# Attention scores by head and 64 tokens on four quarters of the TensorE array, and another order of the first unit

### Which function is being tuned?

```python
k_p = k.reshape(B, H, 72, 8, D).mean(axis=3)          # B, H, D = 8, 8, 64; 576 rows
v_p = v.reshape(B, H, 72, 8, D).mean(axis=3)
scores = matmul(q, k_p^T) / sqrt(D)
attn = exp(scores - max(scores)); attn /= (sum(attn) + 1e-09)
x = matmul(attn, v_p)                                 # as 4608 x 512
h = x @ w_in1                                         # 512 -> 2048
x = where(h >= 1, h, where(h <= -1, 0, (h + 1)**2 / 4)) @ w_out1
h = x @ w_in2
y = (h - tanh(h)) @ w_out2
```

### What was edited?

The scores are no longer made for two heads at once against zero-padded keys, but by head and by 64 tokens: 64 rows of one head's `q` against 64 rows of `k_sum`, 72 columns, into 64 partitions of one of two banks (even heads in one, odd heads in the other). `k_diag`, its clearing and its copies (`place_k`) go; `k_sum` gets two slots. In the first unit the chunk `FUSED` has its subtraction and exponential in one ScalarE operation per head, with the row sum accumulated; the value tails are loaded and summed ahead of the values; VectorE's splits of the values move behind the last reciprocal; pairs 2 and 3 of the transposed probabilities use `g_hi` and `g_lo`, so there are four slots; banks are handed out anew, and the filler products are fewer.

```diff
+def halves(n, c):
+    return [(h * DH, DH, n - 1 if c * P + h * DH < SHIFT * n else n) for h in range(P // DH)]
...
-            def scores(n, k):
-                c, g = divmod(k, GROUPS)
...
-                for row, rows, b in chunks(n)[c]:
-                    for e in range(2):
-                        p = 2 * g + e
-                        last = nc.tensor.matmul(score_bank(n, k)[row:row + rows, e * 2 * KEYS:(e + 1) * 2 * KEYS],
-                                                q_sb[:, c, p, row:row + rows], k_diag[:, b % 2, p, :],
-                                                start=True, stop=True)
-                last.then_inc(scores_done, 1)
+            def scores(n, c):
...
+                for p in range(PAIRS):
+                    if n == 0 and c == 0 and p % 2 == 0:
+                        pe.wait_ge(k_reduced, p // 2 + 1)
+                    for row, rows, b in halves(n, c):
+                        for g in range(GROUPS):
+                            own_rows = slice(g * DH, (g + 1) * DH)
+                            last = nc.tensor.matmul(
+                                score_bank(n, GROUPS * c + g)[row:row + rows, p * KEYS:(p + 1) * KEYS],
+                                q_sb[own_rows, c, p, row:row + rows], k_sum[own_rows, b % 2, p, :], start=True, stop=True)
+                            if p == PAIRS - 1 and row + rows == P:
+                                last.then_inc(scores_done, 1)
...
+        def turned_hi(n, p):
+            return g_hi[:, p, :] if n == 0 and p >= PRING else probT_hi[:, p % PRING, :]
...
+            def take_fused(c):
+                for g in range(GROUPS):
+                    act.wait_ge(max_done, GROUPS * c + g + 1)
+                    nc.scalar.mul(row_neg[:, g, :], row_max[:, c, g, :], -SCORE_SCALE).then_inc(neg_done, 1)
+                for g in range(GROUPS):
+                    act.wait_ge(neg_done, g + 1)
+                    for i in range(HG):
+                        head = 2 * i + g
+                        last = nc.scalar.activation(prob[:, c, i, g * KEYS:(g + 1) * KEYS],
+                                                    score_bank(0, GROUPS * c + g)[:, i * KEYS:(i + 1) * KEYS], ACT.Exp,
+                                                    bias=row_neg[:, g, i:i + 1], scale=SCORE_SCALE,
+                                                    accum_out=row_sum[:, c, head, 0:1])
+                    last.then_inc(exp_done, 1)
...
-            place_k(0, 0)
-            place_k(0, 1)
...
-            nc.vector.memset(k_diag[:], 0.0).then_inc(zeroed, 1)
```

More of the change, by code:

```diff
@@ L62, in chunks, with shifts, sums @@
     return out
+def halves(n, c):
+    return [(h * DH, DH, n - 1 if c * P + h * DH < SHIFT * n else n) for h in range(P // DH)]
+FUSED = 1
+def shifts(n, c, g):
+    return GROUPS * (before(n) + c) + g + 1 - (GROUPS if n > 0 or c > FUSED else 0)
+def sums(n, c):
+    return before(n) + c + 1 - (1 if n > 0 or c > FUSED else 0)
 def regions(n):
@@ L82 @@
 STAGE_AT = BENT_AT + 2 * T
-KD_AT = STAGE_AT + max(KRAW, VRAW)
-VS_AT = KD_AT + 2 * PAIRS * 2 * KEYS
+KS_AT = STAGE_AT + max(KRAW, VRAW)
+VS_AT = KS_AT + 2 * PAIRS * KEYS
 TAIL_AT = VS_AT + VTILES * DH
@@ L117, in build @@
         row_den = sb("row_den", [P, CHMAX, HEADS])
+        row_neg = sb("row_neg", [P, GROUPS, HG])
         row_rcp = sb("row_rcp", [P, CHMAX, HEADS])
         ident = sb("ident", [P, P])
-        k_sum = sb("k_sum", [P, PAIRS, KEYS])
         own = sb("own", [P, 2])
@@ L146, in build @@
         stage = at("stage", STAGE_AT, [P, max(KRAW, VRAW)])
-        k_diag = at("k_diag", KD_AT, [P, 2, PAIRS, 2 * KEYS])
+        k_sum = at("k_sum", KS_AT, [P, 2, PAIRS, KEYS])
         v_sum = at("v_sum", VS_AT, [P, VTILES, DH])
         prob_tail = at("prob_tail", TAIL_AT, [P, CHMAX, 2 * PAIRS * TAIL])
-        prob = at("prob", PROB_AT, [P, CHMAX, GROUPS, HG * KEYS])
+        prob = at("prob", PROB_AT, [P, CHMAX, PAIRS, 2 * KEYS])
         out_sb = at("out_sb", OUT_AT, [P, KT, T])
@@ L176, in build @@
         k_reduced = sem("k_reduced")
-        k_pooled = sem("k_pooled")
         v_halved = sem("v_halved")
@@ L182, in build @@
         first_v_hi = sem("first_v_hi")
+        first_tails_hi = sem("first_tails_hi")
         first_v_split = sem("first_v_split")
@@ L189, in build @@
         exp_done = sem("exp_done")
+        neg_done = sem("neg_done")
         sum_done = sem("sum_done")
@@ L224, in v_raw, with of_group, turned_lo @@
             return v_raw_0[:] if b == 0 else stage[:, 0:VRAW]
+        def of_group(c, g):
+            return prob[:, c].rearrange("p a (e k) -> p a e k", e=2)[:, :, g, :]
+        def turned_hi(n, p):
+            return g_hi[:, p, :] if n == 0 and p >= PRING else probT_hi[:, p % PRING, :]
+        def turned_lo(n, p):
+            return g_lo[:, p, :] if n == 0 and p >= PRING else probT_lo[:, p % PRING, :]
         def pair_of(i):
@@ L230, in build @@
         FIRST_V = score_ps[:, 0:PAIRS * DH].rearrange("p (i d) -> p i d", i=PAIRS)
-        FIRST_TAILS = acc_ps[:, 2, 0:2 * DH].rearrange("p (i d) -> p i d", i=2)
+        FIRST_TAILS = h_ps[:, 0, 0:2 * DH].rearrange("p (i d) -> p i d", i=2)
         def w_dram(layer, i):
@@ L328, in _ @@
             sp.dma_start(q_flat[:, 2 * PAIRS * P:], qT[0, :, 2 * PAIRS * P:]).then_inc(q_loaded, 16)
+            load_v_tails(0)
             load_v_main(0)
-            load_v_tails(0)
             for i in range(NW):
@@ L426, in normalise @@
                 pool.wait_ge(rcp_done, i)
-                tails = prob[:, c].rearrange("p g k -> p (g k)").rearrange("p (a r) -> p a r", r=PAIR_ROWS)[:, :, P:]
+                tails = prob[:, c, :, P:]
                 second = row_rcp[:, c, :].rearrange("p (a e) -> p a e", e=2)[:, :, 1]
@@ L435, in normalise @@
                 pool.wait_ge(tail_done, i)
-                pr = prob[:, c].rearrange("p g (h k) -> p (g h) k", k=KEYS)
+                pr = prob[:, c].rearrange("p a (e k) -> p (a e) k", k=KEYS)
                 nc.gpsimd.tensor_tensor(pr, pr, row_rcp[:, c, :].unsqueeze(2).to_broadcast([P, HEADS, KEYS]),
@@ L489, in second_product @@
                         last.then_inc(acc_done, 1)
-            def scores(n, k):
-                c, g = divmod(k, GROUPS)
[L493 to L497, removed]
+            def scores(n, c):
+                if n == 0 and c < 2:
+                    pe.wait_ge(q_part_loaded[c], 16)
+                if n == 0 and c == 2:
                     pe.wait_ge(q_loaded, 16)
-                if n > 0 and k == 0:
+                if n > 0 and c == 0:
                     pe.wait_ge(q_loaded, 16 * (n + 1))
-                    pe.wait_ge(k_pooled, 2 * (min(n, BATCH - 1) + 1))
-                if n > 0 and k >= 2:
-                    pe.wait_ge(shift_done, GROUPS * before(n) + k - 1)
-                for row, rows, b in chunks(n)[c]:
-                    for e in range(2):
-                        p = 2 * g + e
-                        last = nc.tensor.matmul(score_bank(n, k)[row:row + rows, e * 2 * KEYS:(e + 1) * 2 * KEYS],
-                                                q_sb[:, c, p, row:row + rows], k_diag[:, b % 2, p, :],
-                                                start=True, stop=True)
-                last.then_inc(scores_done, 1)
+                    pe.wait_ge(k_reduced, 2 * (min(n, BATCH - 1) + 1))
+                if n > 0 and c >= 1:
+                    pe.wait_ge(shift_done, shifts(n, c - 1, 1))
+                for p in range(PAIRS):
[9 more added lines that the diff above has]
+                                last.then_inc(scores_done, 1)
             def turn(n, i, bank):
@@ L527, in mix @@
                     at_ = slice(first, first + cols)
-                    for i, (w, x) in enumerate([(v_hi, probT_hi), (v_hi, probT_lo), (v_lo, probT_hi)]):
-                        nc.tensor.matmul(bank[:, at_], w[:, b % 2, p, :], x[:, p % PRING, at_], start=(i == 0), stop=False)
+                    for i, (w, x) in enumerate([(v_hi, turned_hi), (v_hi, turned_lo), (v_lo, turned_hi)]):
+                        nc.tensor.matmul(bank[:, at_], w[:, b % 2, p, :], x(n, p)[:, at_], start=(i == 0), stop=False)
                     last = nc.tensor.matmul(bank[:, at_], v_tail[:, b % 2, p, :], tailT[:, p // 2, at_], start=False,
@@ L535, in attention @@
                 if 0 <= s - 2 < len(chunks(n)):
-                    for g in range(GROUPS):
-                        scores(n, GROUPS * (s - 2) + g)
+                    scores(n, s - 2)
                 if s == 9:
@@ L600, in block_body @@
                     pe.wait_ge(acc_read_dve, 2 * blk + 2)
-            h0, h1 = h_ps[:, 0], h_ps[:, 1]
-            sums = [acc_ps[:, m] for m in range(KT)]
+            h1 = h_ps[:, 1]
+            acc = [acc_ps[:, m] for m in range(KT)]
             def idle_products(bank, count):
                 for _ in range(count):
-                    nc.tensor.matmul(bank, ident[:], k_diag[:, 1].rearrange("p a k -> p (a k)")[:, 0:T], start=True, stop=True)
```

(117 more changed lines are left out.)

5 lines of the change are left out of this document (2 added, 3 removed).

### What does the profiler show before the change?

The page is one execution under the profiler, slowest core; times in us unless marked ns, Lnnn a source line. Parts: engine busy times, 40 slices in busy tenths (PEclk is TensorE's granted clock), DMA queues, the critical chain, the costliest instruction groups (busy, mean ns, idle before and its releaser), DMA issues.

```text
span 1689.6 us, 18029 instructions
## 1 busy us (share of the span) xinstructions
PE 1682.0 (100%) x7720; PEld 1396.7 (83%) x7720; DVE 733.3 (43%) x1214; ACT 517.2 (31%) x914; POOL 181.1 (11%) x153
## 2 busy tenths in 40 slices
PE   8999999999999999999999999999999999999999
PEld 6888888888888888888888888888888888888887
DVE  6646556565655655554443323232322323232322
ACT  5533333333333333322343222222222222222221
POOL 4721111030201103000143000000000000000000
PEclk9999999999999999999999999999999999999999
DMA  9103020110302011010233010101010101010000
GB/s 342 66 1 116 1 87 29 50 66 3 114 1 88 28 51 38 7 44 1 75 100 125 1 50 1 50 1 50 1 50 1 50 1 50 0 50 1 26 0 25
DMA packets 29023, 77.69 MB, mean 46 GB/s; under 512 B 1424, under 2 KB 1424, under 8 KB 26896
## 3 DMA queue, kind: packets, MB, share of 16 engines
q1 hardware_dynamic: 28944, 76.55, 12.9%
HBM read 57.67 MB, written 18.87 MB: 45 GB/s over the span
## 4 chain that ended last, share of the span: by engine, by line
PE 99%; DVE 0%; ACT 0%; issue 0%
PE acc_ps L486 46%; PE h_ps L478 34%; PE att_ps L478 7%; PE score_ps L478 6%; PE score_ps L529 1%; PE att_ps L508 1%; PE score_ps L508 1%; PE att_ps L520 1%; PE att_ps L529 0%; PE att_ps L608 0%; PE score_ps L530 0%; PE score_ps L613 0%; PE score_ps L520 0%; PE acc_ps L608 0%; PE att_ps L530 0%; PE acc_ps L613 0%
## 5 line engine op out<-in xcount | busy, mean ns | idle before, releaser
L486 PE MATMUL acc_ps<-g_hi,wout_hi 128*128 128x512 f32 x1152 | 449.1, 390 | 0.0
L486 PE MATMUL acc_ps<-g_hi,wout_lo 128*128 128x512 f32 x1152 | 448.3, 389 | 0.0
L486 PE MATMUL acc_ps<-g_lo,wout_hi 128*128 128x512 f32 x1152 | 448.3, 389 | 0.0
L478 PE MATMUL h_ps<-x_hi,win_hi 128*128 128x512 f32 x828 | 328.6, 397 | 0.0
L478 PE MATMUL h_ps<-x_hi,win_lo 128*128 128x512 f32 x828 | 322.9, 390 | 0.0
L478 PE MATMUL h_ps<-x_lo,win_hi 128*128 128x512 f32 x828 | 322.5, 389 | 0.0
L847 DVE TENSOR_TENSOR h_ps<-h_ps,bent 128x512 f32<-128x512 f32 x207 | 144.8, 700 | 295.6 <-ACT bent L671 208.7
L486 PEld LDWEIGHTS acc_ps<-g_hi,wout_lo 128*128 128x128 f32 x1152 | 216.3, 188 | 45.2
L486 PEld LDWEIGHTS acc_ps<-g_hi,wout_hi 128*128 128x128 f32 x1152 | 216.4, 188 | 44.5
L486 PEld LDWEIGHTS acc_ps<-g_lo,wout_hi 128*128 128x128 f32 x1152 | 216.2, 188 | 44.4
L836 DVE TENSOR_TENSOR g_lo<-h_ps,g_hi 128x512 fp32r<-128x512 f32 x207 | 142.9, 690 | 124.5 <-ACT g_hi L675 124.5
(11 more groups left out here) (136 smaller groups left out, 1479.3 us busy)
## 6 DMA issues: line engine op xcount, KB each, us to landing
stage<-kT SPq DMA_DIRECT2D x16, 576.0 KB, 4.7
x2T_scratch<-out_sb SPq DMA_DIRECT2D x9, 1024.0 KB, 4.2
x_lo<-x2T_scratch SPq DMA_DIRECT2D x9, 1024.0 KB, 7.3
win_raw<-w_in SPq DMA_DIRECT2D x8, 1024.0 KB, 9.5
wout_raw<-w_out SPq DMA_DIRECT2D x8, 1024.0 KB, 9.6
q_sb<-qT SPq DMA_DIRECT2D x8, 1024.0 KB, 4.8
yT<-out_sb SPq DMA_DIRECT2D x8, 1024.0 KB, 5.1
stage<-v SPq DMA_DIRECT2D x7, 1024.0 KB, 5.3
```

Source lines behind the costliest of these rows:

```text
L478: last = nc.tensor.matmul(h_bank(j, layer), w[:, c, j * P:(j + 1) * P], x_[:, c, :], start=(c == 0 and i == 0), stop=(c == KT - 1 and i == 2))
L486: last = nc.tensor.matmul(acc_ps[:, m, :], w[:, j, m * P:(m + 1) * P], g[:, j % GRING, :], start=(j == 0 and i == 0), stop=(j == FT - 1 an ...
```

### How long did it take before?

| | before |
|---|---|
| time, median of 3 | 1691.45 us |
| the profiled execution's own time | 1691.3 us |
| its span | 1689.6 us |
| PE busy | 1682.0 us, 100% |
| DVE busy | 733.3 us, 43% |
| ACT busy | 517.2 us, 31% |
| POOL busy | 181.1 us, 11% |
| PE on the chain that ended last | 99% |
| granted TensorE clock | 1.0 of full speed |

### What was expected?

TensorE, busy 1682.0 of 1689.6 us, was taken to set the time, with the first unit counting by its chain. From 1691.5 us, 4 us for the first unit and 4 for later units gave 1683.5 us, range 1673 to 1701.

### Did it help?

The edit saved 0.53% of the run time.

| | before | after |
|---|---|---|
| time, median of 6 runs each | 1692.09 us | 1683.03 us (1682.67 to 1683.93) |
| ratio | | 0.9947, 95% interval 0.9937 to 0.9958 |
| the profiled execution's own time | 1691.3 us | 1682.89 us |
| its span | 1689.6 us | 1681.2 us |
| first large product (first feed-forward product) starts | 30.71 us | 27.33 us |

A forecast was written before the change was run, and what follows sets the result against it.

The forecast's parts named there:

- Later units: Eight later attention units, 32 chunks: overlapping quarter-array score products take 21 to 30 us instead of about 30, likeliest gain 4.
- First unit: Start of the kernel, before the large products: shorter VectorE chain, earlier scores and four slots take about 4 us off.
- The earlier start: First unit: scores no longer wait for the copy into zero-padded keys, so the first maximum comes about 1 us earlier.
- VectorE's shorter chain: First unit: VectorE loses one chunk's two subtractions and row sum, and two value splits leave its middle; 1.6 us.
- The four slots: First unit: four slots end the third value product's 0.59 us wait and the turn around it; 1.5 us.
- The other side: Later units: quarters overlap no more than the cut chunk shows, ending near 1714 to 1733 us; chance of slower 0.19.

### Why was the prediction right?

The forecast was 1683.5 us with 1673 to 1701 us, and 1683.03 us were measured. The main cause of the gain is that four small products run in the four quarters of TensorE's array at once: the scores of a full chunk take 0.50 us of it instead of 0.88. With the same products issued quarter after quarter the kernel took 1711.97 us, 29 us more; the kernel before with only the new scores took 1686.14 us, 6 of the 9 us.

**Later units.** The forecast took 0.65 to 0.95 us for a chunk's scores, against 0.89 us before, a gain of 0 to 9 us, likeliest 4. Measured are 0.98 us between the starts of the large products on both sides, or 0.75 us without the large product's own step of 0.23, a saving of 0.13 us in each of 28 full chunks and 0.52 us in each of 4 cut ones, and 5.0 us in all after 0.8 us came back elsewhere. The forecast read the overlap off a cut chunk of before, whose products on half the array came every 0.074 us against 0.11 us on the whole array; that was the right row. What it did not have is the split: a record costs 0.016 us, less than the 0.02 to 0.03 that were estimated, but 0.25 us a chunk go into changing between large products and quarters. With every score issued twice the stretch was 1.48 us, which separates the two. The two errors cancelled, so this term came out near by luck. Part of the 0.25 us could be seen before: the forecast measured from the start of the first small product and so left out the way into it, 0.32 us in the cut chunk against 0.23 us in a full one. Without those 0.25 us the scores would have given about 8 us more (an estimate, 32 x 0.25).

**First unit.** About 4 us were forecast and 3.4 measured, from three terms. They are best compared by marks that every trace has (us; the last column is the sum):

| | to the first maximum | to the last reciprocal | to the first large product | first large product at |
|---|---|---|---|---|
| before | 9.72 | 11.19 | 9.80 | 30.71 |
| the new scores alone | 9.21 | 11.22 | 9.80 | 30.23 |
| after | 8.70 | 9.40 | 9.23 | 27.33 |

- The earlier start, forecast 1 us, gave 1.02 us, but for another reason, so here the forecast's step was wrong and its number right by luck. It was put down to the copy into the zero-padded keys. In the trace before, the second copy ended at 8.39 us while the fillers (products that only keep TensorE busy) ran from 2.29 to 9.20 us, so the fillers held the scores; what held the fillers was the clearing of `k_diag` on VectorE (1.12 to 2.14 us). With it gone they start at 1.59 us, and there is one less of them. The new scores alone, with all six fillers, brought 0.51 of the 1.02 us. What the copy would cost if the fillers ended early is not shown.
- VectorE's shorter chain, forecast 1.6 us, gave 1.8 us from the first maximum to the last reciprocal. Undoing the fused chunk alone (the one whose subtraction and exponential are one ScalarE operation) lengthened it by 1.45 us; the other 0.34 us came with the rest of the new order, in which the two value splits leave this chain, a step that the forecast named without a price. A second effect was not forecast: with that chunk back on VectorE, TensorE is busy for only 1.7 us between 18 and 22 us, its granted clock then falls to 0.50, and 0.44 us more are lost behind the reciprocal.
- The four slots, forecast 1.5 us, are the term that was mis-sized: with two slots alone put back the first large product starts 0.8 us later, and the kernel took 1683.70 us. The forecast had one wait of 0.59 us from the rows of before and set the rest of the 1.5 us for the turn around it, without a row that prices it. The change also put half of the value tails' split on VectorE (0.92 us) between the copies for the first and the second value product, so the second now waits 0.42 us: from the first value product to the first large product it is 4.44 us instead of 4.78. Another 0.26 us came from fewer fillers, which the forecast did not have: before, they kept TensorE from the transposes, which started 1.09 us behind the last reciprocal, and 0.83 us after the change. So the whole stretch gains only 0.57 us.

**The sum.** Two terms of about 4 us, measured as 5.0 and 3.4 us, add up to within 0.5 us of the measured time; as the errors inside both cancelled, so close a hit is luck, while the mechanism, an overlap of four quarters and a shorter first unit, is shown.

**The other side.** The forecast's strongest way to a slower kernel, quarters that do not overlap beyond what the cut chunk shows, with 1714 to 1733 us, did not come, but the run with the quarters in sequence landed almost there, at 1711.97 us: it was a real risk, though the range ended at 1701 us, and what decided it is the order of the loops.

### What carries over to other kernels?

Small products on quarters of the array pay only if neighbours in the queue go to different quarters: here the order of the loops alone was worth 29 us. Going to quarters and back cost 0.25 us each time, so gather such products into few groups; a group of 32 records here won 0.38 us and kept 0.13. When waits are taken from a chain, do not add them up: ask what the same change puts into that chain (here a split of 0.92 us), and whether TensorE is left so idle there that its granted clock falls (here to 0.50, worth 0.44 us).

### What did the runs show of the hardware that was not expected?

- Four products in four quarters start about 0.007 us apart (49.18 to 49.20 us), and the next four 0.06 to 0.1 us later. With the products of one quarter issued in sequence they did not: with some overlap between neighbouring groups, a record took about 0.044 us ((1.88 - 0.48) / 32), against 0.016.
- With the quarters in sequence, the first records of the next quarter's products start (50.38 us) ahead of the last records of the products before them in the program (50.44 to 50.56 us), as the trace dates them.
- The change between large products and quarters costs 0.25 us for both directions; four or eight transposes on the whole array pay nothing for it. Products on half of the array's columns start as late behind a large product as those on quarters (0.32 us against 0.23).
- The fillers at the start run at half speed first: in the trace after, their weight loads are 0.86 us apart up to 4.31 us and 0.43 us apart from 4.95 us on, although the granted clock reads 1.00 throughout. With the scores issued twice, and the same code up to there, they stay 0.86 us apart up to 6.87 us: the ten records took 7.51 us instead of 6.10, and the first large product came 1.0 us later.
